# A fused attention, MLP and mixing kernel: another order in the head, an MLP on centred rows, theta weights rounded on another engine

**Profiler page.** The page is one execution under the profiler, slowest core; times in us unless marked ns, Lnnn a source line. Parts: engine busy times, 40 slices in busy tenths (PEclk is TensorE's granted clock), DMA queues, the critical chain, the costliest instruction groups (busy, mean ns, idle before and its releaser), DMA issues.

```text
span 531.7 us, 8630 instructions
## 1 busy us (share of the span) xinstructions
PE 518.5 (98%) x3292; PEld 470.5 (88%) x3292; DVE 277.9 (52%) x704; ACT 178.5 (34%) x452; POOL 229.6 (43%) x198
## 2 busy tenths in 40 slices
PE   7989999999999999999999999979999999999997
PEld 6778888889889989999889998869888899999997
DVE  6655955657547553222222322144475799995332
ACT  4464543345354412110111100254566424322010
POOL 5495300000000000599999999813244569940000
PEclk9989999999999999999999999989999999999999
DMA  7844244023210003046636623450012366646232
GB/s 205 256 135 157 72 155 147 10 87 91 88 49 22 21 1 120 0 160 263 256 97 238 261 110 149 193 192 2 0 32 87 90 186 192 187 120 198 73 115 89
DMA packets 27689, 65.26 MB, mean 123 GB/s; under 512 B 2816, under 2 KB 12032, under 8 KB 26112
## 3 DMA queue, kind: packets, MB, share of 16 engines
q1 hardware_dynamic: 27648, 64.70, 36.9%
HBM read 45.03 MB, written 19.66 MB: 122 GB/s over the span
## 4 chain that ended last, share of the span: by engine, by line
PE 64%; POOL 24%; DVE 5%; issue 3%; ACT 2%; DMA 1%; POOLq 0%; DVEq 0%; ACTq 0%
PE bank L1752 15%; PE bank L1023 11%; PE bank L1003 11%; PE bank L1787 6%; PE bank L1528 5%; PE bank L570 4%; POOL tok_mixed L833 4%; PE bank L550 3%; PE bank L533 3%; POOL tok_plain L833 3%; POOL w1l L303 2%; POOL w2l L303 2%; POOL tok_mixed L830 2%; PE bank L1241 2%; POOL tok_plain L830 1%
## 5 line engine op out<-in xcount | busy, mean ns | idle before, releaser
L1003 PE MATMUL bank<-xnT,w1h 128*128 128x256 f32 x384 | 73.7, 291 | 1.8 <-DVE xnT L958 1.8
L927 POOL TENSOR_TENSOR rstd<-rtmp,minus_half 128x2 f32<-128x2 f32 x6 | 4.2, 698 | 143.5 <-DVE rtmp L898 143.5
L1241 PE MATMUL bank<-xnT,w1h 128*128 128x384 f32 x256 | 65.2, 335 | 0.0
L1003 PEld LDWEIGHTS bank<-xnT,w1h 128*128 128x128 f32 x384 | 60.2, 192 | 4.7 <-DVE xnT L958 2.0
L1003 PE MATMUL bank<-xnT,w1l 128*128 128x256 f32 x192 | 54.3, 283 | 0.0
L486 ACT ACTIVATE sp_buf<-sp_buf,row_max 128x256 f32<-128x256 f32 (+1 forms) x96 | 46.0, 481 | 19.6 <-DVE row_max L430 19.6
L1752 PE MATMUL bank<-ring,z_hi 128*128 128x384 f32 x192 | 49.5, 338 | 1.0 <-DVE x L1642 1.0
L1222 ACT ACTIVATE hTh<-bank 128x384 fp32r<-128x384 f32 x32 | 15.6, 490 | 100.7 <-PE bank L1241 100.7
L1241 PEld LDWEIGHTS bank<-xnT,w1h 128*128 128x128 f32 x256 | 46.4, 188 | 0.6
L1202 DVE SCALAR_TENSOR_TENSOR hTl<-bank,hTh 128x384 fp32r<-128x384 f32 x32 | 17.7, 557 | 51.3 <-ACT hTh L1222 51.3
L430 DVE CUSTOM_DVE_ANT_0 sp_buf<-bank,bias 128x256 f32<-128x256 f32 (+1 forms) x96 | 32.9, 397 | 20.9 <-PE bank L533 20.8
(11 more groups left out here) (161 smaller groups left out, 1236.6 us busy)
## 6 DMA issues: line engine op xcount, KB each, us to landing
ring<-tok_parts SPq DMA_DIRECT2D x42, 384.0 KB, 3.2
tok_parts<-tok_mixed SPq DMA_DIRECT2D x6, 1536.0 KB, 5.8
raw<-w SPq DMA_DIRECT2D x8, 1024.0 KB, 6.5
tok_parts<-tok_plain SPq DMA_DIRECT2D x6, 1152.0 KB, 5.2
tok_sb<-wtokT SPq DMA_DIRECT2D x6, 768.0 KB, 6.8
v_sb<-vwin SPq DMA_DIRECT2D x16, 256.0 KB, 3.0
k_sb<-kcols SPq DMA_DIRECT2D x16, 200.0 KB, 3.8
q_sb<-qT SPq DMA_DIRECT2D x24, 128.0 KB, 3.2
```

The source lines that it names most:

```text
L1003: last = nc.tensor.matmul(bank_of(n)[:, 0:AN], wt[q][:, d, f * P:(f + 1) * P], xnT[:, AT * c:AT * c + AT, low, d, :], start=(d, m) == orde ...
L1241: last = nc.tensor.matmul(h_bank[f % 2][:, 0:CN], wt[slot][:, d, fs], tokens(low, d), start=first, stop=(d == DC - 1 and wt is w1l))
```

**Timings so far.**

| | before |
|---|---|
| time, median of 3 runs | 532.86 us (531.64 to 534.12) |
| the profiled execution's own time | 533.83 us |
| its span | 531.7 us |
| busy: PE, PEld, DVE, ACT, POOL | 98%, 88%, 52%, 34%, 43% |
| variance written (DVE) | from 23.72 to 23.89 us |
| first centred and scaled rows (DVE, L919) | from 25.32 us |
| mean granted TensorE clock, 30 to 34 us | 0.56 and 0.59 in the two halves |
| mean granted TensorE clock, 350 to 352 and 352 to 354 us | 0.77 and 0.50 |
| low half of a mixing operand (DVE, L1515) at 418.15 us | 0.94 us on the chain |
| rounding of 1,024 columns on ACT (L1482) | 0.95 us on the chain |

**Reference program.**

```python
# attention: batch 2, heads 8, sequence 768, head size 64
scores = q @ k.T / 8 + bias;  a = softmax(where(keep, scores, -1e9));  x = a @ v
# keep: the first 8 keys, and the 96 last ones up to the query
# MLP, width 512, hidden 2048
mu, var = mean(x), mean((x - mu) ** 2)
xn = (x - mu) / sqrt(var + 1e-6) * g_ln
x = x + maximum(xn @ w_ch1, 0) @ w_ch2
# token mixing
theta = x @ w_theta
y = einsum(w_tok_r, x * cos(theta)) + einsum(w_tok_i, x * sin(theta))
u = x + y
out = u + maximum(u @ w_ch, 0)
```

**Modification.** The normed rows become centred rows, and 1/std is multiplied in where the MLP's output is added. In the head, the flag that chooses the general path is loaded before the masks; tables move between engines; the limits are loaded by ACT's queue; the rounding of the first weights goes back from ACT to GpSimd; scores, masks, exponentials and transposes of pair 4 move ahead of the first MLP products; pair 3 is attended with the queries as output rows, without a transpose back; there are fewer filler products. ACT scales and rounds the theta weights. DVE adds the first mixing sum before a low half instead of after it.

```diff
-WARM = (8, 2, 1, 2, 3, 2, 8)
+WARM = (8, 2, 2, 1, 3)
@@ split_raw: all four chunks of the first weights on GpSimd
-                if j == 0 and c >= 2:
-                    eng.wait_ge(first_high, c - 1)
-                else:
-                    eng.tensor_scalar(hi[slot][:, c, :], raw[:, j % 2, c, :], 1.0, 0.0, ALU.mult,
-                                      ALU.add).then_inc(raw_high, 1)
-                    eng.wait_ge(raw_high, j * DC + c + 1 - (2 if j else 0))
+                eng.tensor_scalar(hi[slot][:, c, :], raw[:, j % 2, c, :], 1.0, 0.0, ALU.mult,
+                                  ALU.add).then_inc(raw_high, 1)
+                eng.wait_ge(raw_high, j * DC + c + 1)
@@ tables
+        def tables_scalar(act):
+            act.wait_ge(dist_ready, 1)
+            for bias, dist in ((bias1, dist1[:, :]), (bias0, dist0[:, 0:P])):
+                for h in range(4, 6):
+                    slope = 2.0 ** (-8.0 * (h + 1) / HEADS)
+                    nc.scalar.activation(bias[:, h, :], dist, ACT.Copy, scale=-slope / SCALE).then_inc(act_tables, 1)
@@ pair 3
+        def attend_by_queries(pe, k):
...
+                        last = nc.tensor.matmul(o_bank(k)[:, o:o + DH], probsT[:, k % 2, u, h, c * P:(c + 1) * P],
+                                                v_sb[:, s, value_chunk(t, u, c), DH * h:DH * (h + 1)],
                                                 start=(c == 0), stop=(c == w // P - 1))
+            last.then_inc(attnT_ready, 1)
@@ early_pool
-            split_raw(pool, 0, (0, 1, 2))
+            split_raw(pool, 0)
             norm_root(pool, 0)
-            pool.wait_ge(norm.xn_ready, AT)
-            split_raw(pool, 0, (3,))
             split_raw(pool, 1)
@@ mlp_pool
-            pool.wait_ge(ch_mm, CT * CHUNKS * LATE)
-            pool.wait_ge(theta_loaded, 16)
-            step(nc.gpsimd.tensor_scalar(raw_theta, raw_theta, 1.0 / TWO_PI, None, ALU.mult))
-            step(high(wth[:, :, :], raw_theta))
+            pool.wait_ge(theta_high, 1)
             low(wtl[:, :, :], raw_theta, wth[:, :, :]).then_inc(theta_split, 1)
@@ norm_scale
-            dve.wait_ge(norm.newton_step, 3 * c + 3)
+            dve.wait_ge(norm.mean_ready, c + 1)
...
-                    mean_var[:, t0 + u, 0:1], rstd[:, t0 + u:t0 + u + 1], ALU.subtract,
-                    ALU.mult).then_inc(norm.xn_ready, 1)
+                    mean_var[:, t0 + u, 0:1], None, ALU.subtract).then_inc(norm.xn_ready, 1)
@@ early_out, and add_ch likewise
+                dve.wait_ge(norm.newton_step, 3 * c + 3)
                 dve.wait_ge(turn_mm, n + 1)
-                nc.vector.tensor_tensor(tile, bank_of(n)[:, :].rearrange("p (q d) -> p q d", q=PAIRS), tile,
-                                        ALU.add).then_inc(turn_out, 1)
+                nc.vector.scalar_tensor_tensor(tile, bank_of(n)[:, :].rearrange("p (q d) -> p q d", q=PAIRS),
+                                               rstd[:, c * AT + i:c * AT + i + 1], tile, ALU.mult,
+                                               ALU.add).then_inc(turn_out, 1)
@@ early_tensor
             scores(pe, 0)
+            scores(pe, 1)
             general_tensor(pe)
-            scores(pe, 1)
...
-            keep_busy(WARM[3])
             attend(pe, 1)
             transpose_probs(pe, 2)
             transpose_back(pe, 1)
-            keep_busy(WARM[4])
+            scores(pe, 4)
             attend(pe, 2)
             transpose_probs(pe, 3)
             transpose_back(pe, 2)
-            attend(pe, 3)
-            keep_busy(WARM[5], banks[5])
-            transpose_back(pe, 3)
-            scores(pe, 4)
+            keep_busy(WARM[3], banks[5])
+            attend_by_queries(pe, 3)
             scores(pe, 5)
-            keep_busy(WARM[6], banks[5])
+            transpose_probs(pe, 4)
+            keep_busy(WARM[4], banks[5])
             transpose_first_xn(pe)
@@ early_scalar
-            first_highs(act)
-            copy_attnT(act, 3)
-            exps(act, 4, (0,))
+            exps(act, 4)
+            copy_first_probsT(act, 4)
@@ early_vector
-            masks(dve, 0, (0,))
-            for h in range(2):
-                table(nc.vector, bias0, dist0[:, 0:P], h, tables_ready)
-            masks(dve, 0, (1,))
             dve.wait_ge(over_ready, 1)
             other = dve.value_load(over[0:1, 0:1], min_val=0, max_val=1)
+            masks(dve, 0)
+            masks(dve, 1)
             general_vector(dve, other)
-            for h in range(4, 6):
-                table(nc.vector, bias1, dist1[:, :], h, tables_ready)
-            masks(dve, 1)
...
             invert_den(dve, 2)
+            masks(dve, 4)
             copy_probsT(dve, 3)
...
-            norm_newton(dve, 0)
             norm_scale(dve, 0)
-            masks(dve, 4, (0,))
...
-            masks(dve, 4, (1,))
             masks(dve, 5, (0,))
@@ rotation_vector, called with add(P2) as between
+            if t == TT:
+                between()
             if 3 <= t < TILES + 3:
@@ last_quarter_scalar
+            h_high(act, c0)
+            act.wait_ge(theta_loaded, 16)
+            nc.scalar.activation(raw_theta, raw_theta, ACT.Copy, scale=1.0 / TWO_PI).then_inc(theta_turns, 1)
+            act.wait_ge(theta_turns, 1)
+            act.wait_ge(ch_mm, CT * CHUNKS * LATE)
+            nc.scalar.activation(wth[:, :, :], raw_theta, ACT.Copy).then_inc(theta_high, 1)
@@ mixing_vector
             for t in range(TILES + 1, TT + 3):
-                rotation_vector(dve, t)
-                if t == TT:
-                    add(P2)
+                rotation_vector(dve, t, lambda: add(P2))
```

More of the change, by code:

```diff
@@ L183, in program @@
             sem("iota_ready"), sem("dist_ready"), sem("fill_ready"), sem("mask_step"), sem("over_ready")
-        tables_ready, pool_tables = sem("tables_ready"), sem("pool_tables")
+        tables_ready, pool_tables, act_tables = sem("tables_ready"), sem("pool_tables"), sem("act_tables")
         scores_ready, masked_ready, probs_ready = sem("scores_ready"), sem("masked_ready"), sem("probs_ready")
@@ L189, in program @@
         raw_loaded = [sem(f"raw_loaded{s}") for s in range(2)]
-        raw_high, first_high, w_split = sem("raw_high"), sem("first_high"), sem("w_split")
+        raw_high, w_split = sem("raw_high"), sem("w_split")
         iota_rel = sp_buf[:, 1, 0, 0, :]
@@ L334, in load_v @@
                 sp.dma_start(v_sb[:, s, 0:chunks, :], vwin[b, hp, :, first:first + chunks, :]).then_inc(v_loaded[s], 16)
-            sp.dma_start(lim_i[:, :], limits).then_inc(const_loaded, 16)
             load_qk(0)
@@ L344, in early_sync @@
             load_raw(sp, 0)
+            load_qk(4)
+            sp.dma_start(g_col[:, :], g_ln).then_inc(gain_loaded, 16)
+            load_qk(5)
             load_v(3)
-            load_qk(4)
-            load_qk(5)
-            sp.dma_start(g_col[:, :], g_ln).then_inc(gain_loaded, 16)
             load_raw(sp, 1)
@@ L411, in tables_vector @@
                 table(nc.vector, bias1, dist1[:, :], h, tables_ready)
+            for h in range(2):
+                table(nc.vector, bias0, dist0[:, 0:P], h, tables_ready)
+        def tables_scalar(act):
[4 more added lines that the diff above has]
+                    nc.scalar.activation(bias[:, h, :], dist, ACT.Copy, scale=-slope / SCALE).then_inc(act_tables, 1)
         def table(eng, bias, dist, h, done):
@@ L426, in masks @@
                 if k < PAIRS:
-                    dve.wait_ge(pool_tables if hp % 2 else tables_ready, 4 * (hp // 2) + 4 - 2 * u)
+                    if hp == 0:
+                        dve.wait_ge(tables_ready, 4 - 2 * u)
+                    elif hp == 2:
+                        dve.wait_ge(act_tables, 4 - 2 * u)
+                    else:
+                        dve.wait_ge(pool_tables, 4 * (hp // 2) + 4 - 2 * u)
                 table_of = bias0 if t == 0 and u == 0 else bias1
@@ L469, in write_x @@
             dve.wait_ge(den_step, 2 * k + 2)
-            dve.wait_ge(attn_ready, k + 1)
+            if k < PAIRS - 1:
+                dve.wait_ge(attn_ready, k + 1)
+            else:
+                dve.wait_ge(attnT_ready, k + 1)
             r = AT * (k % DENS)
@@ L491, in copy_attnT @@
             act.wait_ge(attnT_ready, k + 1)
-            if k == PAIRS - 1:
-                act.wait_ge(attn_ready, k)
             nc.scalar.activation(attnT[:, 0:AN], o_bank(k)[:, 0:AN], ACT.Copy).then_inc(attnT_copied, 1)
@@ L500, in transpose_back_pair @@
         def transpose_back_pair(pe, k):
-            pe.wait_ge(attnT_copied, k + 2)
+            pe.wait_ge(attnT_copied, k + 1)
             for j in range(2 * AT):
@@ L510, in write_x_pair @@
             dve.wait_ge(den_step, 2 * k + 4)
-            dve.wait_ge(attn_ready, k + 2)
+            dve.wait_ge(attn_ready, k + 1)
             to = other * (BATCH * UNITS - AT * k) + AT * k
@@ L524, in scores @@
                     pe.wait_ge(probsT_copied[u], k - 1)
+                if k == PAIRS + 2:
```

(56 more changed lines are left out.)

**Predicted.** TensorE was taken to bound the whole, almost never idle after the first MLP product at 28.80 us. From 532.9 us, 5.0 (head), 4.3 (theta) and 0.9 (mixing sum) were subtracted, giving 522.7 us, between 519.0 and 526.5.

**Effect.** New time over old: 0.9827, so faster.

The changed kernel takes 523.65 us (median of 4 runs, 523.45 to 523.84) against 533.07 us (531.64 to 534.12) for the kernel before, whose median is now of four runs, the three above among them: a ratio of 0.9827, 95% interval 0.9809 to 0.9845. That is 9.4 us.

What follows compares the result with a forecast made beforehand.

Steps and rivals of the forecast that it cites:

- Theta: Theta weights scaled and rounded off GpSimd: longest TensorE wait and slow products behind it go; 4.5 us, counted as 4.3.
- Head: Path before and among the first MLP products: shorter norm, attention, masks and transposes; 5.3 us, counted as 5.0.
- The norm: In the head: centred rows take GpSimd's power, three Newton steps and hops off the path; about 1.5 us.
- Attention by queries: In the head: attending by queries drops a copy and two transposes; about 0.7 us.
- Flag and tables: In the head: flag before masks, two tables on ScalarE, so pair 1's masks follow pair 0's directly; about 1.2 us.
- Pair 4: In the head: its transposes, 1.94 us amid the first MLP products, go ahead of them into idle time.
- Mixing sum: In the mixing: moving it ahead of a 0.94 us low half removes the 1.0 us wait; counted as 0.9 us.
- The way to end slower: Crowded head leaves TensorE gaps, 1.2 GHz lasts through 15 us of MLP, costing 7 to 8 us; slower: 0.04.

**Why the prediction was right.**

It forecast 522.7 us, within 519.0 to 526.5; the time is 523.65 us. It counted 5.0 us for the head, 4.3 us for theta and 0.9 us for the mixing. The two large terms were right in size, the small one was wrong, and the sum of 10.2 us came out as 9.4 us.

**Main cause.** TensorE is the limit, and what gained was what stood in front of it at two places. At the theta products, a 2.8 us wait and the low clock behind it went: with the theta weights moved to ScalarE alone, the kernel took 528.54 instead of 533.07 us, 4.5 us less. In the head, a shorter way to the first MLP product and less between the first products gave the rest: from that kernel to the changed one it is another 4.9 us of time, and the first output product starts 4.9 us earlier (37.12 instead of 42.03 us).

**Theta: right, 4.3 us counted, 4.5 us measured alone, 4.7 us between the traces.** ScalarE's two passes took 1.91 and 1.92 us (1.9 estimated), GpSimd's low half began 3.2 us earlier against TensorE (3.2 forecast), and twelve products fell from 4.52 to 2.73 us. ScalarE had the time: in the kernel before it was idle for 1.6 us in front of each hidden group there. What the prediction did not see is that the low clock is not in every execution: those of the kernel before at a mean clock of 1.0 took 531.5 us, and against these moving theta gains only 3.0 us.

**Head: right as a sum, 5.0 us counted, 4.9 us found; its parts were less so.** Between the two profiled executions it is 5.5 us, but 0.6 us of that is a low-clock stretch from 30 to 34 us, which the forecast left out and another execution of the same head did not have. That the sum came out so close is in part luck.

- The norm, forecast 1.5 us: 1.5 us in the traces, when the rows were scaled before the transposes again with GpSimd held (525.68 us, 2.0 us slower). The prediction missed what else hangs on it. The change lets GpSimd split weights straight through the norm. With the rows scaled and no hold, Newton step and rows each met a subtraction of GpSimd (1.26 and 1.31 us) and waited for its end: DVE's Newton step took 1.13 us instead of 0.16, the rows 2.21 instead of 1.00 us, and the kernel 528.47 us, 4.8 us above the changed one. Centred rows leave that stretch of DVE short enough to be through at 23.59 us, beside GpSimd's power and rounding; its next subtraction starts at 24.46 us.
- Attention by queries, forecast 0.7 us: 0.3 us between the traces, not tried alone. From the copy of pair 3's transposed probabilities to its division it took 2.59 instead of 2.87 us. A copy and two transposes are gone, but the twelve products with the probabilities stationary took 1.52 us instead of 0.88 us, which the forecast did not count.
- Flag and tables, forecast 1.2 us: pair 0's copy came 1.39 us earlier and pair 3's 1.07 us, though the limits arrived 0.71 us later on ScalarE's queue. The flag, named first as the reason, is worth little by itself: loaded late again in the changed kernel, in one execution, it moved pair 0's copy by 0.14 us. In the kernel before, a pause of 1.21 us stood between the masks of pair 0 and of pair 1, and two tables of 0.71 us together behind it; with the tables on ScalarE, a pause there (0.87 us) falls for the most part where DVE waits anyway. What the tables give alone was not tried.
- Pair 4, forecast 1.9 us: 1.9 us in time with it put back (525.55 us), 1.5 us at full clock, but in another way than said. The 1.94 us of its transposes was read at the low clock, though the forecast meant to leave that out: eight such transposes take 1.04 us at full clock (at 34.43 us in the kernel before). The idle time that it was to go into was not quite free: its masks hold up pair 3's copy until its keys have landed, and the rows came 0.86 us later for it (22.72 instead of 21.86 us). It regains more: rows to first product went from 3.48 us in the kernel before to 2.10 us, since no mask or exponential of pair 4 stands between, and the stretch from first product to first output product fell from 13.87 to 12.30 us.

**Mixing sum: the step that failed.** That moving the first sum ahead of a low half "takes away the 1.0 us wait" and gives 0.9 us was read from the wait alone, without asking what DVE owes next. It gave nothing. The wait at the first sum did go, and a wait of 1.37 us appeared 27 us later, before the fourth product that TensorE runs: DVE works through low halves, differences, the second sum and the start of the third with hardly a pause there (busy 5.7 to 5.9 of each 6 us from 408 to 432 us), and TensorE reached it early. Five of its instructions there take 1.6 us instead of 0.7 us, each beside a subtraction of GpSimd. With the sum put back alone the kernel took 523.53 us, against 523.65 us; in the traces the move costs 0.4 us, because the three low halves behind the sum take that much longer.

**The way to end slower**, new gaps on TensorE with the 1.2 GHz level lasting through 15 us of MLP behind them (536 us), did not occur in the changed kernel: its clock was 1.0 in all four executions. But it was a real one: with rows scaled and GpSimd not held, and in the one execution of the kernel with its flag loaded late, where the keys of pair 4 landed 1.6 us later, gaps of 2.9 and 2.2 us on TensorE were followed by stretches at 1.2 GHz. Worked out from the windows, they lasted some 3.5 us (granted clock of 0.93, 0.50 and 0.71 in the one, 0.64 and 0.51 in the other, of 2 us each), not the 15 us feared.

**What to carry to other kernels.**

A wait of the bottleneck engine is gained only if the engine that it waited for has slack until the next meeting; follow that engine to the next place where it is waited for before counting the wait. When a change lets GpSimd work beside a chain of short DVE instructions, look at what GpSimd is doing during each of them: here letting it run on, instead of holding it until the rows were written, cost 2.8 us where the rows were scaled. Before pricing work that is to move, ask at which clock its duration was read. And where the low clock sets in behind a gap in only some executions, read medians with the clocks beside them: of theta's 4.5 us, 3.0 us are there at full clock, and 1.5 us come from the executions that fell to the low clock.

**What the runs showed of the hardware that was not expected.**

- It matters which fp32 operand is stationary. Twelve products with a stationary side of 64 columns and a moving one of 128 took 0.88 us, twelve with 128 and 64 took 1.52 us, nearly the time of their weight loads (1.42 us). TensorE's weight loads in the changed kernel, for the one and the other:

```profile
16.91 0.64 PEld L578 LDWEIGHTS bank<-probsT,v_sb 128*64 128x64 f32 x12 [0.33 <-issue]
...
19.29 1.42 PEld L594 LDWEIGHTS bank<-v_sb,probsT 128*128 128x128 f32 x12 [0.44 <-issue]
```

- A DVE instruction on two columns took 1.13 us beside a GpSimd subtraction, and 0.16 us without one: it ended as the subtraction ended, so it waited for the whole of it. A DVE subtraction of 512 columns took 1.59 us beside one of GpSimd, and 0.68 us without.
- The same head, to 0.01 us, ran at a granted clock of 0.56 to 0.59 from 30 to 34 us in one execution and at 1.0 in another. The kernel before ranges from 531.5 to 534.4 us by its clock, the changed one from 523.45 to 523.84 us.
